# Two tiles of q and k in one transfer of 1 MB

### What does this kernel compute?

```python
# q, k, v: (8, 8, 576, 64), chunks of 64 along the sequence
scores = scale * np.matmul(q_c, k_c.transpose(0, 1, 2, 4, 3))
scores = scores - np.max(scores, axis=-1, keepdims=True)
attn = np.exp(scores)
attn = attn / (np.sum(attn, axis=-1, keepdims=True) + 1e-09)
out = np.matmul(attn, v_c)
# x = out as (4608, 512) rows
e_idx = np.argmax(x @ w_gate, axis=1)            # 8 experts
# per expert e, for its tokens: relu(x @ w1[e]) @ w2[e], times two gates
# then: h = x @ w_in;  elu(h) @ w_out            # d_ff 2048
```

### What was edited?

One transfer of 1 MB now brings q and k of two tiles, with rows of 8 KB, into a ring of three buffers of that size. The host lays the two tiles of a pair side by side in each row. The transfer for pair m waits until the scores of tile 2m - 5 are made. The tile's own half is picked on TensorE by `n % 2`. The first weight piece is asked for behind the pair before the last, the second and third behind the last pair.

```diff
@@ -71,7 +71,7 @@
     GROUPS = [(t, min(t + 4, TILES - 4)) for t in range(0, TILES - 4, 4)] + [(TILES - 4, TILES - 2), (TILES - 2, TILES)]
     GROUP = 4
     V1 = D + 1
-    LOADS, XR, SCATTERS = 4, 12, 4
+    LOADS, DOUBLES, XR, SCATTERS = 4, 3, 12, 4
     ITERS = TILES + 9
     assert DM == H * D == T3 and FC == 2 * KC == PPE and FC2 == 2 * PPE and PIECE == 2 * DM
     assert w_stream.shape[0] == PPE + E * PPN and PPN % STAGES == 0
@@ -129,7 +129,7 @@
         stage = [sb(f"stage{i}", [P, PIECE]) for i in range(STAGES)]
 
         part1 = ExitStack()
-        qk = [sb(f"qk{i}", [P, 2, PAIRS, 2, CH], on=part1) for i in range(LOADS)]
+        qk = [sb(f"qk{i}", [P, 2, 2, PAIRS, 2, CH], on=part1) for i in range(DOUBLES)]
         v_in = [sb(f"v_in{i}", [P, PAIRS, 2, V1], on=part1) for i in range(LOADS)]
         pT = [sb(f"pT{i}", [P, PAIRS, 2, CH], on=part1) for i in range(2)]
         shifted = [sb(f"shifted{i}", [P, 2, PAIRS, CH], on=part1) for i in range(2)]
@@ -191,7 +191,7 @@
         id_chain = sem("id_chain")
         gates_loaded = sem("gates_loaded")
         banks_zeroed = sem("banks_zeroed")
-        qk_loaded = [sem(f"qk_loaded{i}") for i in range(LOADS)]
+        qk_loaded = [sem(f"qk_loaded{i}") for i in range(DOUBLES)]
         v_loaded = [sem(f"v_loaded{i}") for i in range(LOADS)]
         scores_made, max_made, shifted_made, exp_made = sem("scores_made"), sem("max_made"), sem("shifted_made"), sem("exp_made")
         pT_made, pT_read, attn_made = sem("pT_made"), sem("pT_read"), sem("attn_made")
@@ -261,15 +261,14 @@
             for a, w in enumerate((w_gate, w_output_gate)):
                 sp.dma_start(gates[:, :, a * E:(a + 1) * E], w.rearrange("(k p) e -> p k e", p=P)).then_inc(gates_loaded, 16)
 
-            def load_tile(n):
-                s = n % LOADS
-                wait(sp, scores_made, n - LOADS + 1)
-                sp.dma_start(qk[s][:, :, :, :, :].rearrange("p a r c t -> p (a r c t)"), qk_t[n]).then_inc(qk_loaded[s], 16)
-
-            for n in range(TILES):
-                load_tile(n)
-                if n >= TILES - STAGES:
-                    load_piece(n - (TILES - STAGES), n - (TILES - STAGES), 0)
+            for m in range(TILES // 2):
+                wait(sp, scores_made, 2 * (m - DOUBLES + 1))
+                sp.dma_start(qk[m % DOUBLES][:, :, :, :, :, :].rearrange("p n a r c t -> p (n a r c t)"), qk_t[m]).then_inc(qk_loaded[m % DOUBLES], 16)
+                if m == TILES // 2 - 2:
+                    load_piece(0, 0, 0)
+                if m == TILES // 2 - 1:
+                    load_piece(1, 1, 0)
+                    load_piece(2, 2, 0)
 
             for n in range(STAGES, PPE):
                 load_piece(n, n % STAGES, n + 1 - STAGES)
@@ -873,8 +872,8 @@
             def iteration(it):
                 n = it
                 if real(n):
-                    s = qk[n % LOADS]
-                    pe.wait_ge(qk_loaded[n % LOADS], lap(n, LOADS))
+                    s = qk[n // 2 % DOUBLES][:, n % 2]
+                    pe.wait_ge(qk_loaded[n // 2 % DOUBLES], lap(n // 2, DOUBLES))
                     wait(pe, shifted_made, n)
                     for r in range(PAIRS):
                         for hh in range(2):
@@ -1078,7 +1077,7 @@
         return a.reshape(b // 2, 2, h // 2, 2, s // 64, 64, d).transpose(0, 4, 3, 6, 2, 1, 5).reshape(tiles, P, -1)
 
     values = v.reshape(b // 2, 2, h // 2, 2, s // 64, 64, d).transpose(0, 4, 3, 5, 2, 1, 6).reshape(tiles, P, h, d)
-    given = {'qk_t': np.concatenate([turned(q), turned(k)], axis=2),
+    given = {'qk_t': np.concatenate([turned(q), turned(k)], axis=2).reshape(tiles // 2, 2, P, -1).transpose(0, 2, 1, 3).reshape(tiles // 2, P, -1),
              'v_1': np.concatenate([values, np.ones((tiles, P, h, 1), values.dtype)], axis=3).reshape(tiles, P, -1)}
     for name in ('moe_w_gate', 'moe_w_output_gate'):
         given[name] = np.asarray(inputs[name])
```

### What does the profiler show before the change?

One profiled execution on the slowest core, in us unless ns is written; L12 is line 12 of the kernel. 1 busy time (PEld: TensorE's weight loads), 2 busy tenths in 40 slices (PEclk: granted clock), 3 DMA queues, 4 the chain that ended last, 5 costly groups with the idle time before them and its releaser, 6 DMA issues.

```text
span 1449.2 us, 24919 instructions
## 1 busy us (share of the span) xinstructions
PE 1376.4 (95%) x9386; PEld 1227.7 (85%) x9387; DVE 602.8 (42%) x1065; ACT 465.3 (32%) x804; POOL 170.6 (12%) x300
## 2 busy tenths in 40 slices
PE   7998189999999999999999999999999999999996
PEld 6997189999999999998888888888888888888885
DVE  5666335625434535344343433433333343333422
ACT  3666325424433434333122222222122231221321
POOL 1444400000000000006410100101001010000101
PEclk9988589999999999999999999999999999999998
DMA  8887426715344544432010010101001010010000
GB/s 273 277 274 264 162 90 245 243 71 204 116 159 145 188 159 148 148 117 74 1 59 0 24 35 0 58 0 58 0 0 58 0 58 0 14 43 0 29 0 29
DMA packets 46179, 138.56 MB, mean 96 GB/s; under 512 B 6640, under 2 KB 6640, under 8 KB 46128
## 3 DMA queue, kind: packets, MB, share of 16 engines
q1 hardware_dynamic: 17760, 60.86, 12.4%
q0 software_dynamic: 15792, 52.74, 10.4%
q10 hardware_dynamic: 12576, 24.27, 5.1%
HBM read 94.57 MB, written 43.01 MB: 95 GB/s over the span
## 4 chain that ended last, share of the span: by engine, by line
PE 92%; issue 2%; DMA 2%; POOL 1%; DVE 1%; ACT 0%; ACTq 0%; SPq 0%; POOLq 0%; DVEq 0%
PE psum L947 28%; PE psum L949 28%; PE psum L948 28%; PE psum L957 2%; PE psum L935 2%; PE psum L883 2%; PE psum L901 1%; PE psum L894 1%; PE psum L908 1%; DMA stage<-in_w_stream 1%; POOL rows_dram L349 0%; DMA x_in<-rows_dram 0%; DMA rows_dram<-zeros 0%; DMA qk<-in_qk_t 0%; ACT wa_hi L447 0%
## 5 line engine op out<-in xcount | busy, mean ns | idle before, releaser
L611 ACT ACTIVATE elu<-psum 128x512 f32<-128x512 f32 x144 | 86.1, 598 | 551.5 <-PE psum L949 551.5
L830 DVE TENSOR_SCALAR elu<-elu 128x512 f32<-128x512 f32 x144 | 62.1, 432 | 467.4 <-ACT elu L611 467.4
L947 PE MATMUL psum<-wa_hi,h_hi 128*128 128x512 f32 x576 | 225.3, 391 | 0.0
L949 PE MATMUL psum<-wa_hi,h_lo 128*128 128x512 f32 x576 | 224.3, 389 | 0.0
L948 PE MATMUL psum<-wa_lo,h_hi 128*128 128x512 f32 x576 | 224.2, 389 | 0.0
L948 PE MATMUL psum<-xs_lo,wb_hi 128*128 128x512 f32 x576 | 224.1, 389 | 0.0
L949 PE MATMUL psum<-xs_hi,wb_lo 128*128 128x512 f32 x576 | 224.1, 389 | 0.0
L947 PE MATMUL psum<-xs_hi,wb_hi 128*128 128x512 f32 x576 | 224.1, 389 | 0.0
L947 PE MATMUL psum<-xs_hi,wa_hi 128*128 128x400 f32 (+1 forms) x448 | 144.8, 323 | 6.1 <-issue 6.1
L766 DVE SCALAR_TENSOR_TENSOR h_lo<-psum,h_hi 128x512 fp32r<-128x512 f32 x112 | 77.2, 690 | 164.4 <-ACT h_hi L532 164.2
L947 PE MATMUL psum<-h_hi,wa_hi 128*128 128x400 f32 (+1 forms) x448 | 145.1, 324 | 0.1
(11 more groups left out here) (141 smaller groups left out, 1868.6 us busy)
## 6 DMA issues: line engine op xcount, KB each, us to landing
stage<-in_w_stream SPq DMA_DIRECT2D x80, 512.0 KB, 3.5
qk<-in_qk_t SPq DMA_DIRECT2D x36, 512.0 KB, 5.1
x_in<-rows_dram POOLq DMA_DIRECT2D x14, 1024.0 KB, 6.1
y_dram<-y_out ACTq DMA_DIRECT2D x14, 1024.0 KB, 6.3
v_in<-in_v ACTq DMA_DIRECT2D x36, 260.0 KB, 4.3
rows_dram<-zeros POOLq DMA_DIRECT2D x9, 1024.0 KB, 7.5
x_in<-y_dram POOLq DMA_DIRECT2D x8, 1024.0 KB, 5.7
elu<-y_dram POOLq DMA_DIRECT2D x1, 1024.0 KB, 5.7
```

Of the source, the lines that this page charges most:

```text
L611: act.activation(elu_e[f % 2], mid[f % 4][:, :], ACT.Exp).then_inc(e_made, 1)
L830: dve.tensor_scalar(elu_e[f % 2], elu_e[f % 2], 1.0, -1.0, ALU.min, ALU.add).then_inc(t_made, 1)
L947: pe.matmul(dst, a[0], b[0], start=first, stop=False)
L949: return pe.matmul(dst, a[1], b[0], start=False, stop=last)
```

### What were the times without the change?

| | |
|---|---|
| time, median of 3 runs | 1452.48 us (1450.7 to 1456.26) |
| profiled execution: time, span | 1450.64 us, 1449.2 us |
| TensorE busy | 1376.4 us (95%) |
| VectorE, ScalarE, GpSimd busy | 42%, 32%, 12% |
| DMA, mean over the span | 96 GB/s |
| q and k transfers | 36 of 512 KB, 5.1 us from issue to landing (median) |

### Faster or slower?

Change in run time: +0.82%.

The changed kernel takes 1463.51 us (median of 6 runs, 1461.28 to 1467.45); beside it the kernel before took 1451.59 us (6 runs, 1446.92 to 1456.26). The ratio is 1.0082, with a 95% interval of 1.0057 to 1.0107: slower by about 12 us. The profiled execution took 1463.12 us, its span is 1461.6 us.

What follows compares the result with a forecast made beforehand. The prediction took TensorE as the limit in the 140 us attention stage the change touches. Its small path terms summed to zero to plus 1 us, with the clock gaps expected to stay, giving 1453 us, range 1446 to 1460.

Steps and rivals of the forecast that it cites:

- Halving the number of transfers takes nothing off the path directly.: Attention stage: transfers of q and k run ahead of TensorE, only the first score matmul waits (6.7 us), so no direct gain.
- The first tile, +1.3 to 1.8 us: Start of attention: the first score matmul waits for two tiles' bytes, another 0.52 MB, plus 1.3 to 1.8 us.
- The weight piece asked for earlier, up to -1.4 us.: End of attention: first weight piece issued about two tiles earlier, so ScalarE's 1.4 us wait should go, up to minus 1.4.
- I expect them to stay.: Attention: TensorE's gaps without visible wait, and the lower clock after them (about 4 and 6 us), were expected to remain unchanged.
- sum of zero to +1 us: Attention stage: later first tile, earlier weight piece and pairs asked for further ahead together cost zero to plus 1 us.
- asking four tiles ahead: Attention: later pairs are asked for four tiles ahead instead of three, covering a longer landing; no size given.
- Larger rows may lengthen or shift them: Attention: if TensorE's gaps come from instructions sharing the crowded DMA engines, larger rows may change them either way; no size.
- The way to the other side: Attention: fewer, larger rows ease DMA, gaps shrink, clock stays up, 8 to 10 us saved, 1444 us; faster by over 0.5%: 0.13.

### Why was the prediction wrong?

**The main cause.** The loss of about 12 us comes from asking for 1 MB of q and k at one moment instead of 512 KB: the three forms that do so are 0.5 to 0.9% slower than the kernel before, the two that ask for 512 KB at a time 0.1 to 0.2%, within noise. In the changed kernel's trace the time goes where TensorE's own instructions, brought 16 KB at a time by a queue of the same DMA engines, come late. TensorE stands still in mid-group, 10.3 us in sum instead of 4.8, and its clock falls to the half level behind the longer gaps, for 34.1 us instead of 17.1. Five forms of the transfer, in ratios to the kernel before:

| asked for at one moment | form | ratio (95% interval) |
|---|---|---|
| 1 MB | one transfer, rows of 8 KB (the change) | 1.0082 (1.0057 to 1.0107) |
| 1 MB | one transfer, rows of 4 KB | 1.0049 (1.0023 to 1.0075) |
| 1 MB | two transfers, rows of 4 KB | 1.0094 (1.0061 to 1.0126) |
| 512 KB | a transfer per tile, rows of 4 KB, in the new buffers | 1.0015 (0.9995 to 1.0036) |
| 512 KB | half of a pair, every other partition, rows of 8 KB | 1.0014 (0.9990 to 1.0038) |

With 15 of the changed kernel's 18 transfers left out, TensorE's unexplained gaps fell from 10.3 to 1.5 us, and the score matmuls were through at 130.9 us instead of 148.6. That ties the gaps to the traffic of q and k. Of the 1 MB forms, the one with rows of 4 KB has an interval that reaches into those of the 512 KB forms; the other two lie clear of them.

**The sum of the loss**, from the two profiled executions, each within 1 us of its kernel's median. The first score matmul starts at 9.3 us instead of 6.7: +2.6. The unexplained gaps take 10.3 us instead of 4.8: +5.5. Up to the last score matmul the clock's records have 37.5 us at half clock instead of 27.3; in the changed kernel 181 matmuls ran in 13.6 us at half clock and 360 in the next 13.6 us at full clock, so each microsecond loses half a microsecond: +5.1. TensorE's waits for VectorE's shifted scores fall from 6.8 to 4.7 us: -2.1. Together 11.1 us, of 11.3 us by which the last score matmul comes later. Not all of the half clock lies behind the gaps: 3.4 of the 37.5 us, and 10.2 of the 27.3, stand at the end of the stage behind TensorE's waits for data. The rest of the kernel is the same: from the last score matmul to the end of the run all seven profiled executions of complete kernels took 1312 to 1315 us.

**"Halving the number of transfers takes nothing off the path directly."** Right: no score matmul but the first waited for q and k, before or after.

**The first tile, +1.3 to 1.8 us** for the bytes of a second tile. In the two traces it is +2.6 us (first transfer 7.02 us instead of 4.45), more than forecast. But the term scatters: three other kernels whose first tile waits for a whole pair started at 8.0, 8.0 and 8.4 us, that is +1.3 to +1.7, as forecast. One of them, every other partition, has a ratio of only 1.0014, and the two transfers asked for together started at 7.7 us and lost the most. The late start does not make the change slow.

**The weight piece asked for earlier, up to -1.4 us.** ScalarE's wait for it is gone as forecast. In the kernel before, the chain to VectorE's shifted scores ran through that piece,

```profile
108.82 8.46 DMA stage<-in_w_stream
```

and TensorE's longest wait for those scores stood there, 3.7 us; after the change the longest is 2.5. So the -2.1 in the sum above is in part this term; no run parts it from the rest.

**"I expect them to stay."** This is the step that failed. The prediction named the gaps in which TensorE waits for nothing visible, and the crowded DMA engines as their possible source, and then set their change to zero without a reason. They doubled, and with the clock they make up +10.6 us, nearly all of the loss. The sum of zero to +1 us thus missed by 11. That sum is also narrower than its own terms, +1.3 to 1.8 less up to 1.4, which give about zero to +1.8. And asking four tiles ahead was counted only as cover for a longer landing, not as traffic that comes in one piece.

**"Larger rows may lengthen or shift them"**, the gaps. The wrong handle. The rows do no measurable harm: with 8 KB rows and 512 KB at a time the ratio is 1.0014, and per DMA engine the rate was 20.3 GB/s with 4 KB rows (14.62 MB in 45.9% of 16 engines, 12 to 110 us) and 21.0 with 8 KB rows. What is asked for together is what counts. In the traffic of the changed kernel from 25 to 45 us (DMA share in tenths and GB/s, 40 slices) bursts stand beside pauses:

```profile
DMA  8796699954146720000004886869998835869489
GB/s 224 266 206 160 266 377 344 442 213 147 66 95 108 300 79 0 0 0 0 0 0 83 129 316 123 189 275 385 410 442 341 340 146 112 204 229 209 115 336 410
```

and in the kernel before it runs more evenly in the same stretch:

```profile
DMA  5695898768978769999997899796979596999796
GB/s 111 95 329 153 246 328 336 111 191 316 164 197 320 324 169 257 281 353 361 279 324 186 213 312 353 231 228 237 214 229 360 234 198 245 310 348 360 254 360 156
```

The pause near 33 to 35 us falls partly in the time at half clock behind the gap at 25 us, so it is a consequence as well as a sign.

**The way to the other side**, that larger rows ease the engines and save 8 to 10 us, did not come: the rate per engine hardly moved (20.3 to 21.0 GB/s), and the gaps grew. The Trainium skill, DMA: Bandwidth & Descriptors, section Bandwidth, gives the rule to batch DMAs to at least 1 MiB for at least 75% of the peak rate. In this kernel, where the transfers were not what TensorE waited for, the forms with 1 MB at one moment were 0.5 to 0.9% slower.

**What stays open.** How a burst holds back an instruction transfer inside the DMA engines was not measured. The traces show only when the transfers began: with the traffic of q and k left out, each one up to 100 us began at least 70 of TensorE's instructions ahead of need; in the changed kernel the one at the longest gap began after TensorE had stopped. "At one moment" is parted from "earlier" only in part. In all three slow forms the tiles of a pair are also asked for one and two tiles sooner than in the kernel before; the form with every other partition asks for every 512 KB one tile sooner, evenly, and is as fast as before (1.0014). A pair asked for together but no sooner than before was not run. Nor is the size of a portion everything: with 512 KB at a time into 64 neighbouring partitions, which kept the DMA engines busy 0.96 of the time, the gaps were 18.9 us and the kernel took 1479.8 us.

One profile per form does not show a dose in the gaps: in single executions they were 4.8 us in the kernel before, 9.0 and 10.7 in the two other forms that ask for 512 KB, and 9.4 to 10.3 in the three that ask for 1 MB. What separates the forms is their times over 6 to 12 runs, and in the traces the end of the score matmuls (137 to 143 us against 145 to 154) and, less sharply, the time at half clock before it (24 to 34 us against 31 to 51, from the clock's records). The granted clock that is on record for every run says the same over more executions. Twice its missing share times the span is the time at half clock in the whole run, the later stages included. In one series it was on average 101 us with two transfers asked for together (7 runs), against 81 us with half of a pair at a time (12) and 80 us before (18). The changed kernel had 97 us (6 runs). In the other series it was 87 us with one transfer of 1 MB and rows of 4 KB (7 runs), against 85 us with a transfer per tile (10) and 85 us before (16): the loss of that form is hardly in the clock.

### What carries over to other kernels?

When an engine stops in mid-group where the program has no wait, count its instructions between the gaps and look at the instruction queue's packets: a long unrolled stage of short instructions depends on the DMA engines even when no data is late. In such a stage try asking for data in smaller portions that still land in time, spread over the stage (512 KB against 1 MB here; still smaller ones were not run), and keep them spread over the partitions; fewer and larger transfers save nothing if nobody waits for them. Price a gap on TensorE with the time at half clock that follows it.

### What did the hardware show unexpectedly?

A transfer of 512 KB into 64 neighbouring partitions moved 14.0 GB/s per DMA engine (packets of 8 KB took 582 ns on average) where one into every other partition moved 20.3 (401 ns): 26 us between two kernels that differ in nothing else (1479.8 and 1453.77 us, each in its own series of runs). An instruction transfer of 16 KB mostly took about 1 us (up to 1.95), and behind the gaps TensorE went on 1.3 to 1.5 us after it had ended, so one that began only after TensorE had stopped cost 2.92 us.
